# Attention taken in groups of two tiles, with V two groups back, in a fused attention, spectral mixer and gated MLP kernel

**Profile.** One profiled execution on the slowest core, in us unless ns is written; L12 is line 12 of the kernel. 1 busy time (PEld: TensorE's weight loads), 2 busy tenths in 40 slices (PEclk: granted clock), 3 DMA queues, 4 the chain that ended last, 5 costly groups with the idle time before them and its releaser, 6 DMA issues.

```text
span 436.6 us, 7080 instructions
## 1 busy us (share of the span) xinstructions
PE 420.4 (96%) x2648; PEld 361.4 (83%) x2648; DVE 223.8 (51%) x467; ACT 167.3 (38%) x420; POOL 188.5 (43%) x136
## 2 busy tenths in 40 slices
PE   2999999999999999999999999999999999999996
PEld 1667777777688899999999987887887899999885
DVE  5478888887659972332233656246234213233222
ACT  4456666666549832332241015325223311011220
POOL 3958999980000388866743100000000283442442
PEclk9999999999999999999999999999999999999999
DMA  7536455310000020022000060000003000000222
GB/s 230 219 106 222 149 188 189 117 44 2 2 5 2 11 87 0 2 78 115 0 2 0 2 253 0 2 0 0 2 0 97 0 0 2 0 0 0 97 96 96
DMA packets 9730, 26.35 MB, mean 60 GB/s; under 512 B 1248, under 2 KB 2528, under 8 KB 9696
## 3 DMA queue, kind: packets, MB, share of 16 engines
q1 hardware_dynamic: 8064, 20.66, 13.7%
q0 software_dynamic: 1344, 5.24, 3.6%
q10 hardware_dynamic: 288, 0.00, 0.0%
HBM read 22.76 MB, written 3.15 MB: 59 GB/s over the span
## 4 chain that ended last, share of the span: by engine, by line
PE 88%; DVE 7%; ACT 2%; issue 1%; DMA 1%; POOL 0%; SPq 0%; ACTq 0%
PE ps L1117 22%; PE ps L1118 21%; PE ps L1119 21%; PE ps L1174 8%; PE ps L1135 7%; PE ps L1153 3%; PE ps L1187 2%; PE ps L1181 2%; DVE xtl L848 1%; DVE ps L987 1%; DVE sin_sb L990 1%; PE ps L1155 1%; DMA k_raw<-in_k_t 1%; DVE cos_sb L984 1%; DVE sin_sb L994 1%
## 5 line engine op out<-in xcount | busy, mean ns | idle before, releaser
L1117 PE MATMUL ps<-tok_hi,zl 128*128 128x384 f32 x192 | 64.2, 335 | 0.3 <-POOL zl L501 0.3
L1118 PE MATMUL ps<-tok_lo,zh 128*128 128x384 f32 x192 | 64.1, 334 | 0.0
L1119 PE MATMUL ps<-tok_hi,zh 128*128 128x384 f32 x192 | 64.1, 334 | 0.0
L559 ACT ACTIVATE probs<-ps,neg_max 128x132 f32<-128x132 f32 (+1 forms) x96 | 35.2, 380 | 37.5 <-DVE neg_max L836 37.3
L1012 DVE TENSOR_TENSOR x_t<-ps,x_t 128x768 f32<-128x768 f32 x16 | 15.3, 957 | 58.6 <-PE ps L1119 58.6
L501 POOL TENSOR_TENSOR zl<-cos_sb,zh 128x768 fp32r<-128x768 f32 x8 | 19.4, 2424 | 56.3 <-ACT zh L668 56.2
L533 POOL DMA_DIRECT2D wo_raw<-in_moe_w_out x1 | 0.8, 791 | 86.0 <-PE ps L1119 86.0
L1117 PEld LDWEIGHTS ps<-tok_hi,zl 128*128 128x128 f32 x192 | 36.0, 188 | 0.8 <-POOL zl L501 0.8
L1118 PEld LDWEIGHTS ps<-tok_lo,zh 128*128 128x128 f32 x192 | 36.0, 188 | 0.0
L1119 PEld LDWEIGHTS ps<-tok_hi,zh 128*128 128x128 f32 x192 | 36.0, 188 | 0.0
L528 POOL TENSOR_TENSOR vl<-vn_sb,vh 128x768 fp32r<-128x768 f32 x8 | 19.6, 2448 | 37.2 <-ACT vh L718 37.2
(11 more groups left out here) (147 smaller groups left out, 1114.4 us busy)
## 6 DMA issues: line engine op xcount, KB each, us to landing
tok_raw<-in_w_tok SPq DMA_DIRECT2D x6, 768.0 KB, 6.9
v_raw<-in_v_p SPq DMA_DIRECT2D x8, 384.0 KB, 3.0
out<-o_sb SPq DMA_DIRECT2D x12, 256.0 KB, 2.0
k_raw<-in_k_t SPq DMA_DIRECT2D x7, 394.0 KB, 5.2
q_raw<-in_q_t SPq DMA_DIRECT2D x7, 384.0 KB, 4.2
sp_raw<-in_w_sp SPq DMA_DIRECT2D x3, 768.0 KB, 5.9
in_raw<-in_moe_w_in POOLq DMA_DIRECT2D x1, 2048.0 KB, 8.4
th_raw<-in_moe_w_theta POOLq DMA_DIRECT2D x1, 1024.0 KB, 5.7
```

Source lines behind the costliest of these rows:

```text
L559: act.activation(probs[i % 2][:, cols, h], s_ps[i % 2][:, h, cols], ACT.Exp, bias=neg_max[:, i % 2, h:h + 1], accum_out=sums[:, i, h:h + 1 ...
L1117: pe.matmul(dst, w_lo, m_hi, start=first, stop=False)
L1118: pe.matmul(dst, w_hi, m_lo, start=False, stop=False)
L1119: return pe.matmul(dst, w_hi, m_hi, start=False, stop=last)
```

**Timings so far.**

- median of 3 runs: 438.61 us (438.47 to 441.02)
- the profiled execution's own time: 438.41 us
- its span in the trace: 436.6 us, granted TensorE clock 1.00
- busy in the span: PE 420.4, VectorE 223.8, ScalarE 167.3, GpSimd 188.5 us
- busy in 60 to 80 us (attention): PE 19.76, VectorE 16.75, ScalarE 12.61, GpSimd 19.19 us of 20
- busy in 100 to 120 us: PE 18.83, VectorE 13.95, ScalarE 10.89, GpSimd 0.00 us of 20
- busy in 130 to 140 us (sines, cosines): PE 10.00, VectorE 10.00, ScalarE 9.60 us of 10
- products with V of the same tile, one head pair apart: start at 56.70 and 69.48 us
- last product with V, first theta product: start at 115.28 and 116.08 us
- `den` operation with GpSimd busy, and idle: 1.05 us at 60.17, 0.16 us at 104.81

**Task.**

```python
def _attn_ref(q, k, v, n_sink, window):          # q, k, v: (2, 8, 768, 64)
    scores = scale * np.matmul(q, k.transpose(0, 1, 3, 2))
    is_sink = pos[None, :] < int(n_sink)         # 4
    rel = pos[:, None] - pos[None, :]
    in_window = (rel >= 0) & (rel < int(window)) # 128
    scores = np.where(is_sink | in_window, scores, -1000000000.0)
    scores = scores - np.max(scores, axis=-1, keepdims=True)
    a = np.exp(scores)
    a = a / (np.sum(a, axis=-1, keepdims=True) + 1e-09)
    return np.matmul(a, v)

def _moe_ref(x, w_theta, w_tok_r, w_tok_i, w_ch):  # x: (2, 768, 512), all heads side by side
    theta = x @ w_theta
    zr, zi = x * np.cos(theta), x * np.sin(theta)
    y = np.einsum('ts,bsd->btd', w_tok_r, zr) + np.einsum('ts,bsd->btd', w_tok_i, zi)
    u = x + y
    return u + np.maximum(u @ w_ch, 0.0)

def _moe2_ref(x, w_in, w_spatial, b_spatial, w_out):
    h = np.maximum(x @ w_in, 0.0)
    u, v = h[..., :512], h[..., 512:]
    v_n = (v - mean(v)) / np.sqrt(var(v) + 1e-06)
    v_s = np.einsum('ts,bsd->btd', w_spatial, v_n) + b_spatial[None, :, None]
    return (u * v_s) @ w_out
```

**Patch.** The step of one tile becomes a group of two. TensorE does the scores of group g (two tiles), V of group g-2 (two tiles), then the turns of the probabilities of group g-1. ScalarE does four exponentials of group g and then copies the two turned blocks of group g-1; VectorE takes the maxima of the two tiles of group g and then makes the two diagonals of group g-1. `probs` has four buffers in place of two. The result is taken in units of four tiles in place of three (12 units in place of 16), and the copy to `x_t` is by ScalarE. The ScalarE loop is unrolled. At the end the last two products with V stand behind theta(0), and the last turn of x behind theta(2). GpSimd makes the high and low parts of tiles 2 to 5 of the token weights after the last head pair instead of between the pairs. Where a "..." stands among the lines of the diff, removed lines (they stand in the kernel above) or blank ones are left out.

```diff
--- before.py
+++ after.py
@@ -25,6 +25,11 @@
 PAIRS = HEADS // 2
 HALVES = TILES // 2
 TURNS = 2 * BATCH * KC
+ALL = GT * PAIRS
+GROUPS = ALL // 2
+UNIT = 4
+UNITS = ALL // UNIT
+UNITS_OF = GT // UNIT
 HALFSEQ = SEQ // 2
 CHUNK = 512
 NCHUNK = ROWS // CHUNK
@@ -114,9 +119,10 @@
         assert 3072 + 4 * K_COLS <= 2 * ROWS * 4
         o += 3072 + K_ROOM
         v_raw = [at(f"v_raw{b}", o + 3072 * b, [P, TILES, P], F32) for b in range(2)]
...
+        probs = [at(f"probs{b}", o + 6144 + 8 * FOLD * b, [P, FOLD, 2], F32) for b in range(4)]
+        o += 6144 + 32 * FOLD
+        x_raw = [at(f"x_raw{b}", o + 2048 * b, [P, UNIT, P], F32) for b in range(2)]
+        o += 4096
         p_t = [at(f"p_t{b}", o + 1536 * b, [P, 3 * P], F32) for b in range(2)]
         p_d = [at(f"p_d{b}", o + 3072 + 1024 * b, [P, 2, P], F32) for b in range(2)]
@@ -206,9 +212,9 @@
         unfit = at("unfit", small + 224, [P, 2], F32)
         general = at("general", small + 512, [P, 1], I32)
         neg_max = at("neg_max", small + 64, [P, 2, 2], F32)
...
+        sums = at("sums", small + 384, [P, GT, 2], F32)
+        den = at("den", small + 96, [P, UNIT, 2], F32)
+        rden = at("rden", small + 128, [P, UNIT, 2], F32)
         half_pi = at("half_pi", small + 192, [P, 1], F32)
         stats = at("stats", small + 384, [P, VT, 6], F32)
         mean_var = at("mean_var", small + 256, [P, VT, 2], F32)
@@ -335,9 +341,13 @@
         block = ctx.enter_context(nc.Block())
...
+        def diagonals(m):
+            return (TILES - 1) * (m // TILES) + m % TILES
+        def place(u):
+            return u // UNITS_OF, u % UNITS_OF * UNIT
         def z_of(turn):
@@ -479,20 +489,20 @@
             split_pair(1, 1)
             v_steps(1, 1)
             split_tok(0)
...
+            for no in range(2, 2 * PAIRS):
                 split_pair(no, no % 2)
                 v_steps(no, no % 2)
...
                 if no == 2:
                     pool.dma_start(th_raw[:, :, :], w_theta.rearrange("(c p) n -> p c n", p=P)).then_inc(s_th_raw, 16)
...
+                    split_tok(1)
+                elif no < 3 + KC:
                     split_theta(no - 3)
...
             pool.iota(g_rel[:, :], pattern=[[-1, SEQ]], base=0, channel_multiplier=1,
                       allow_small_or_imprecise_dtypes=True).then_inc(s_g_iota, 1)
+            for tile in range(2, TILES):
+                split_tok(tile)
             def z_low(turn):
@@ -551,47 +561,49 @@
         @block.scalar
         def _(act):
...
+            def exps(m):
+                i = m % TILES
                 for h in range(2):
                     act.wait_ge(s_max, 2 * m + h + 1)
                     cols = slice(0, FOLD if i else P)
...
+                    act.activation(probs[m % 4][:, cols, h], s_ps[m % 2][:, h, cols], ACT.Exp,
+                                   bias=neg_max[:, m % 2, h:h + 1],
+                                   accum_out=sums[:, m % GT, h:h + 1]).then_inc(s_exp, 1)
             def x_high(t):
                 act.activation(xth[x_set(t)][:, :, :], x_t[:, :, t * P:(t + 1) * P], ACT.Copy).then_inc(s_xth[t % 2], 1)
...
+            def copy_pt(m):
+                cols = slice(0, 3 * P if m % TILES else 2 * P)
                 act.wait_ge(s_pt, m + 1)
...
+                act.activation(p_t[m % 2][:, cols], pt_ps[m % 2][:, cols], ACT.Copy).then_inc(s_ptc, 1)
+            def copy_o(u):
+                act.wait_ge(s_pv, UNIT * u + UNIT)
+                if u >= 2:
+                    act.wait_ge(s_to, u - 1)
+                act.activation(x_raw[u % 2][:, :, :], o_ps.rearrange("p (t q) -> p t q", q=P), ACT.Copy).then_inc(s_oc, 1)
+            def copy_x(u):
+                n, row = place(u)
+                act.wait_ge(s_tr, u + 1)
+                act.activation(x_t[:, n, row * P:(row + UNIT) * P], tr_ps, ACT.Copy).then_inc(s_xt, 1)
+            def group(g):
+                if g % 2 == 0 and g >= 6:
+                    copy_x((g - 6) // 2)
+                for m in (2 * g, 2 * g + 1):
+                    exps(m)
+                if g % 2 == 1 and g >= 3:
+                    copy_o((g - 3) // 2)
+                if g >= 1:
+                    for m in (2 * g - 2, 2 * g - 1):
+                        copy_pt(m)
             act.dma_start(lims_i[:, 0:2], n_sink.partition_broadcast(P)).then_inc(s_lims, 16)
             act.dma_start(lims_i[:, 2:4], window.partition_broadcast(P)).then_inc(s_lims, 16)
@@ -599,21 +611,26 @@
                 act.wait_ge(s_qk_first[part], 32)
                 act.activation(q_hi[0][:, q_cols], q_raw[:, q_cols], ACT.Copy, scale=SCALE).then_inc(s_first_hi, 1)
                 act.activation(k_hi[0][:, k_cols], k_raw[:, k_cols], ACT.Copy).then_inc(s_first_hi, 1)
...
+            for g in range(GROUPS - 2):
+                group(g)
             act.wait_ge(s_general, 2)
             by_general = act.value_load(general[0:1, 0:1])
...
+            for g in range(GROUPS - 2, GROUPS):
+                group(g)
+            copy_x(UNITS - 3)
+            act.wait_ge(s_split, 5 * (2 * PAIRS - 1))
+            act.wait_ge(s_pv, (2 * PAIRS - 1) * TILES)
+            act.wait_ge(s_xt, UNITS - 2)
+            for t in range(2):
+                x_high(t)
+            for m in (ALL - 2, ALL - 1):
+                copy_pt(m)
             for t in range(2, 4):
                 x_high(t)
...
+            copy_o(UNITS - 1)
+            copy_x(UNITS - 2)
+            copy_x(UNITS - 1)
+            act.wait_ge(s_xt, UNITS)
             with act.If(by_general > 0):
@@ -821,26 +838,27 @@
                 dve.scalar_tensor_tensor(general[:, :], lims[:, 0:1], float(SINKS), unfit[:, 0:1], ALU.not_equal,
                                          ALU.max).then_inc(s_general, 1)
...
+            def maxima(m):
                 cols = slice(0, P)
...
+                if m % TILES:
                     dve.wait_ge(s_sc, 2 * m + 2)
...
+                    dve.copy_predicated(s_ps[m % 2][:, :, 0:P], tri_r[:, :].bitcast(I32).unsqueeze(1).broadcast_to([P, 2, P]),
+                                        s_ps[m % 2][:, :, FOLD:FOLD + P]).then_inc(s_fold, 1)
+                    dve.wait_ge(s_fold, diagonals(m))
                     cols = slice(0, FOLD)
                 for h in range(2):
                     dve.wait_ge(s_sc, 2 * m + h + 1)
...
+                    dve.tensor_reduce(neg_max[:, m % 2, h:h + 1], s_ps[m % 2][:, h, cols], AX.X, ALU.max,
                                       negate=True).then_inc(s_max, 1)
...
+            def diagonal(m):
+                if m % TILES:
+                    dve.wait_ge(s_ptc, m + 1)
+                    dve.tensor_tensor(p_d[m % 2][:, :, :], pt_ps[m % 2][:, 0:2 * P].rearrange("p (h q) -> p h q", h=2),
+                                      tri_c[:, :].unsqueeze(1).broadcast_to([P, 2, P]), ALU.mult).then_inc(s_ptd, 1)
             def x_low(t):
@@ -848,78 +866,60 @@
                 dve.tensor_tensor(xtl[x_set(t)][:, :, :], x_t[:, :, t * P:(t + 1) * P], xth[x_set(t)][:, :, :].bitcast(F32),
                                   ALU.subtract).then_inc(s_xtl[t % 2], 1)
...
+            def weights(u):
+                dve.wait_ge(s_exp, 2 * UNIT * (u + 1))
+                _, row = place(u)
+                dve.tensor_scalar(den[:, :, :], sums[:, row:row + UNIT, :], DEN_EPS, None, ALU.add).then_inc(s_den, 1)
+                dve.wait_ge(s_den, 2 * u + 1)
                 dve.reciprocal(rden[:, :, :], den[:, :, :]).then_inc(s_den, 1)
...
+            def normalise(u):
+                n, row = place(u)
+                dve.wait_ge(s_den, 2 * u + 2)
+                dve.wait_ge(s_to, u + 1)
+                dve.tensor_tensor(x_sb[:, row:row + UNIT, n * P:(n + 1) * P].rearrange("p t (h d) -> p t h d", h=2),
+                                  tr_ps.rearrange("p (t h d) -> p t h d", t=UNIT, h=2),
+                                  rden[:, :, :].unsqueeze(3).broadcast_to([P, UNIT, 2, HD]), ALU.mult).then_inc(s_norm, 1)
+            def group(g):
+                for m in (2 * g, 2 * g + 1):
+                    maxima(m)
+                if g % 2 == 1 and g >= 5:
+                    normalise((g - 5) // 2)
+                if g == 0:
+                    first_low(1)
+                else:
+                    for m in (2 * g - 2, 2 * g - 1):
+                        diagonal(m)
+                if g % 2 == 0 and g >= 4:
+                    weights((g - 4) // 2)
+                if g == 3:
+                    limits()
             first_low(0)
...
+            for g in range(GROUPS - 2):
+                group(g)
             dve.wait_ge(s_general, 2)
             by_general = dve.value_load(general[0:1, 0:1])
...
+            for g in range(GROUPS - 2, GROUPS):
+                group(g)
+            for t in range(2):
+                x_low(t)
+            for m in (ALL - 2, ALL - 1):
+                diagonal(m)
+            weights(UNITS - 2)
+            normalise(UNITS - 2)
+            weights(UNITS - 1)
```

(128 more changed lines are left out.)

102 lines of the change are left out of this document (removed).

**Predicted.** TensorE was taken to bound attention before, VectorE and ScalarE taking turns after the change. A gain of 7 us less 1.5 and 2.8 us left about 2.7 us: 435.9 us, range 430 to 441.5 us.

**Effect.** Change in run time: +0.9%.

The changed kernel takes 443.79 us (median of 9 runs, 439.8 to 444.56) against 438.61 us before (438.16 to 441.02): the ratio is 1.009, with a 95% interval of 1.0057 to 1.0123. It is slower by 0.9%, and it varies: its runs lie between 439.8 and 444.6 us, and seven of the nine of the kernel before within 1 us. The execution in the first trace is the fastest of its nine (439.8 us, span 438.0 us); the mean granted clock was 0.992 in it and 0.981 to 0.988 in those of 442 us and more, against 1.000 before.

A forecast was written before the change was run, and what follows sets the result against it.

The forecast's parts named there:

- VectorE and ScalarE would set the pace: Attention loop: VectorE and ScalarE take turns, about 3.95 us a group of two tiles, against 4.26 us.
- 24 groups at that pace would gain 7 us: Attention: 24 groups at about 3.95 us gain 7 us, VectorE's x_t copy having left this path.
- one theta product more and the deeper pipeline: End of attention: V one group later costs 1 to 2 us, one more theta before the last x_t copy 2.8 us.
- nothing else would change behind the last copy: Behind the last x_t copy: the net, 7 - 1.5 - 2.8 us, held no further term.
- The strongest way to the other side: Attention loop: den waits on GpSimd (1.05 us, not 0.16), handovers 0.1 us dearer; 4.35 us a group, 443.5 us; slower by over 1%: 0.16.
- grouping halves them: TensorE in attention: two tiles to a group halve the switches between kinds of product, about 0.1 to 0.15 us each.

**Why the prediction was wrong.**

The main cause of the measured slowdown: in the new order, small VectorE operations that wait for GpSimd lie in the loop that sets the pace, and TensorE pauses behind them and then, in part, runs at half clock. The one that costs most is `den`, the addition of 1e-9 to eight sums of exponentials. With this addition, twelve operations on 8 elements a row, left out, the changed kernel took 434.31 us in place of 443.47 us. Between one execution of each, 6.1 us of this lie in the five head pairs before the last, behind the waits themselves; the other 3.4 us lie at the end of attention, where a half clock stood with the addition and none without it, behind a thin stretch that both have, and that this share comes of the addition is not shown.

- **That VectorE and ScalarE would set the pace, at 3.95 us a group, against 4.26 us before: right.** The changed kernel took 11.4 to 12.1 us for three groups where `den` was short and the clock full, 3.8 to 4.0 us a group. The folds no longer wait for TensorE (0.2 us in place of 11.3), and the diagonals wait for ScalarE (22.1 us in place of 0.2).
- **That 24 groups at that pace would gain 7 us: wrong.** This is the step that failed. The sum took the addition for `den` at a price without its wait for GpSimd, and had no term for the five operations on the window's limits at all. In the kernel before, `den` already took 0.68 to 1.38 us in ten of its sixteen rows, but TensorE set the pace, and VectorE had slack. In the changed kernel it took up to 1.64 us between the last diagonal and the next maxima, where nothing hides it. The two longest operations on the limits took 0.28 and 0.16 us before, and 0.99 and 1.73 us in the changed kernel, because they now fall beside subtractions of GpSimd. So up to the start of the last head pair the first trace (an execution of 439.8 us) gained 3.4 us (98.52 to 95.16) and not 6; a longer execution (444.2 us) gained 1.5 us (97.02). With the addition for `den` left out the same stretch gained 7.8 us (90.68), more than was forecast.
- **The clock of TensorE was not in the sum.** Before, TensorE ran at 1.00 throughout. In the changed kernel it stood 1.6 to 2.3 us in one piece, or 1.13 and 0.81 us shortly one after the other, and the granted clock then fell, in some of these places, to 0.50, which is 1.2 GHz in place of 2.4, for some 3 to 4 us. One head pair with a `den` of 1.64 us and such a stretch took 14.31 us, and 12.07 us with a `den` of 0.84 us and none: 0.8 us of waiting, 1.4 us with the clock. How many pauses are followed by a half clock differs from execution to execution (mean clock 0.992 in one of 439.8 us, 0.985 in one of 444.2 us), and the times with it. The Trainium skill, in "TensorE: Matmul & The Clock Gate", section "What's actually happening", describes these two levels and a gate that follows the engine's activity; the traces agree, with 1.00 ahead of a pause and 0.50 behind it.
- **That one theta product more and the deeper pipeline would give back 4.3 us at the end: right in size where the clock was full.** From the start of the last head pair to the last copy to `x_t` the kernel before took 24.05 us, the first trace of the changed kernel 27.44 us, 3.4 us more, with some 0.9 us of the pace's gain falling in it. In an execution with a half clock at this place it took 30.19 us, 6.1 us more.
- **That nothing else would change behind the last copy: wrong, by about 1.4 us.** The copy starts at the same time (122.57 and 122.60 us), but ScalarE's first rounding stands behind a branch, and came 2.75 us after the copy in place of 0.55 us; VectorE's chain of theta goes on 1.4 us later, which is all of the difference between the two spans, 436.6 and 438.0 us. Putting this copy back on VectorE did not help: the rounding came 2.86 us after it, with 444.64 us. In the kernel before, VectorE stood 2.52 us behind its own branch at this place, of which 1.33 us lay in the chain. What made ScalarE's branch cheap before is open. The Trainium skill, in "Runtime: NRT & Kernel Launch", section "Instruction fetch mechanics", says that a taken branch to code outside the window already fetched must wait for a transfer. The unrolled ScalarE program lies differently than the looped one did, so this would fit; it was not isolated.
- **The strongest way to the other side** was named as `den` waiting for GpSimd and dearer handovers, 4.35 us a group and 443.5 us. The first half of the reason was right, and the rows for `den` beside a busy GpSimd were there to read. That the time was met as well is in part luck: 0.09 us more in each of 24 groups and the 4.3 us given back add up to 445, not 443.5 us; the groups took 4.07 us on the mean in the first trace and 4.19 us in the longer one; the handovers were not dearer; and the stall at the limits, the clock and ScalarE's branch, none of them in it, made up the rest.

In the longer execution (span 442.4 us, 5.8 us more than before, where 2.7 us less was forecast) the miss divides like this: 4.6 us less gained up to the last head pair, 2.7 us more from there to the last copy, most of it with the half clock, and 1.2 us behind it.

Moving only the limits to the start took 438.84 us, 4.6 us less than the changed kernel. Leaving out `den`'s addition took 434.31 us, and both together 433.70 us, 1.1% faster than the kernel before (ratio 0.9893, 0.9815 to 0.9972): the grouping, the V two groups back and the units of four do win the time that the pace promised, once VectorE's loop is free of waits for GpSimd.

**What to carry to other kernels.**

When a change moves the limit from TensorE to a loop of two other engines, list every small operation in that loop with the longest duration that the trace shows for it, not the median: what was hidden is now paid in full. An operation that was always short may only have stood beside an idle GpSimd, as the ones on the limits did (0.16 us, then 1.73), so look also at what GpSimd will do at its new place. Work that happens rarely (a check, a sum of eight numbers) goes where no GpSimd tensor operation runs beside it, or is left out. And a pause of TensorE is priced with the clock behind it: runs that spread over 5 us with a mean clock below 1.00 are a sign to look for the pauses.

**What the runs showed of the hardware.**

- A VectorE `TENSOR_SCALAR` on 8 elements a row in SBUF took 0.16 us beside an idle GpSimd, and up to 1.64 us when it started while a GpSimd `TENSOR_TENSOR` ran; it ended with GpSimd's operation, within 0.04 us (in two executions of the changed kernel 64.61 beside 62.72 + 1.87 = 64.59 us, and 40.52 beside 40.49 us; in the kernel before 61.22 beside 61.20 us). So its wait depends on how much of GpSimd's operation is left, and the same operation can take 0.84 us in one execution and 1.64 us in another. A `RECIPROCAL` of the same size in the same place was not held: in the kernel without the addition it took 0.191 to 0.203 us in all 12 places, and six of them lay inside a `TENSOR_TENSOR` of GpSimd. The Trainium skill, in "GPSIMD Engine Reference", section "1. Specifications", says that GpSimd shares its SBUF interfaces with VectorE and contends with its instructions that use two ports or two SBUF inputs; the rows agree in that some instructions are held and others not, and do not show in which mode each one ran.
- Products of two tiles behind one another run without the gaps at the turns of kind: two tiles' scores follow at 62.42, 62.65, 62.77, 62.89, 63.01 and 63.13 us, 0.12 us apart but for the first. The weight loads wait 0.17 us only ahead of the first of a kind (62.42 us). From 36 to 105 us such waits add up to 5.6 us in 33 places, against 13.3 us in 63 before, so grouping halves them, as forecast.
- The half clock does not follow the same pause each time: behind a `den` of 1.61 us and a pause of 1.57 us (67.22 us, in the execution of 439.8 us) the clock stayed at 1.00, and behind 1.64 us and 1.60 us (43.13 us, in the one of 444.2 us) it fell.
